# A convolution of the second tile's main channels on GpSimd in place of diagonal products on TensorE

### What is the reference?

```python
def reference(x, weight, moe_w_in, moe_w_out, moe2_w_in, moe2_w_out):
    w = softmax(weight)                                    # 8 heads x 7 taps
    x_unf = x_pad[:, arange(S)[:, None] + arange(7), :]    # causal window of 7 tokens
    x = einsum('hk,bskhg->bshg', w, x_unf)                 # per-channel convolution
    h = x @ moe_w_in;  x = (h * cos(h)) @ moe_w_out        # layer 1 ("A")
    h = maximum(x @ moe2_w_in, 0)
    return (h * h) @ moe2_w_out                            # layer 2 ("B")
```

### What was edited?

TensorE no longer makes the second tile's main sums. GpSimd does, in 13 operations of 128x512 elements: a product with the first tap, and for each of the six other taps a product into `y_side` and an addition to the sums in `conv`. They stand in GpSimd's program ahead of its weight loads, and each waits for the one before. ScalarE's `read(3)` and `split_x1_main(first)`, and through it VectorE's, wait for the last of them in place of TensorE's last product.

```diff
-        conv_pe = y["A"][:, 0, :]
         def main_sums(turn):
-            return conv_pe if turn.peeled and turn.i == 0 else conv_main
+            return conv_main
+            def next_main_taps():
+                pool.wait_ge(taps_step, 4)
+                pool.wait_ge(x1_hi, 1)
+                pool.wait_ge(x1_made, 1)
+                pool.wait_ge(x_next_loaded, 16)
+                sums = conv_parts[:, 0:2, :]
+                pool.tensor_scalar(sums, parts_next[:, 0:2, 0:HALF_TOK], taps[:, 0:1], None, ALU.mult)\
+                    .then_inc(next_tap_done, 1)
+                one = y_side[:, :].rearrange("p (s n) -> p s n", s=2)
+                pool.wait_ge(diag_made, K)
+                for k in range(1, K):
+                    pool.wait_ge(next_tap_done, k)
+                    pool.tensor_scalar(one, parts_next[:, 0:2, k:k + HALF_TOK], taps[:, k:k + 1], None, ALU.mult)\
+                        .then_inc(next_scaled, 1)
+                    pool.wait_ge(next_scaled, k)
+                    pool.tensor_tensor(sums, sums, one, ALU.add).then_inc(next_tap_done, 1)
+
+            next_main_taps()
             pool.wait_ge(late_lo, 2)
             layer2_up_high(0)
@@ TensorE
-            def main_taps():
-                pe.wait_ge(x_next_loaded, 16)
-                for k in range(K):
-                    mm = pe.matmul(conv_pe.rearrange("p (s n) -> p s n", s=2), diag[:, k, :],
-                                   parts_next[:, 0:2, k:k + HALF_TOK], start=k == 0, stop=k == K - 1)
-                mm.then_inc(conv_made, 1)
                         if turn.i == 0 and p == 2:
-                            main_taps()
-                        elif turn.i == 0 and p == 3:
+                            continue
+                        if turn.i == 0 and p == 3:
                             up_two(turn, (s - 1, s))
@@ ScalarE, read_h
-                        act.wait_ge(conv_made, 3)
+                        act.wait_ge(next_tap_done, K)
+                        act.wait_ge(conv_made, 2)
```

More of the change, by code:

```diff
@@ L249, in tile_program @@
         conv_made = sem("conv_made")
+        next_tap_done, next_scaled = sem("next_tap_done"), sem("next_scaled")
         filled = {k: sem(f"filled_{k}") for k in "AB"}
```

### What did one profiled run look like?

One profiled execution on the slowest core, in us unless ns is written; L12 is line 12 of the kernel. 1 busy time (PEld: TensorE's weight loads), 2 busy tenths in 40 slices (PEclk: granted clock), 3 DMA queues, 4 the chain that ended last, 5 costly groups with the idle time before them and its releaser, 6 DMA issues.

```text
span 2232.0 us, 46927 instructions
## 1 busy us (share of the span) xinstructions
PE 2225.9 (100%) x19511; PEld 2208.1 (99%) x19511; DVE 1762.8 (79%) x1801; ACT 1736.3 (78%) x1853; POOL 7.5 (0%) x14
## 2 busy tenths in 40 slices
PE   9999999999999999999999999999999999999999
PEld 7999999999999999999999999999999999999998
DVE  8987778877778777788777887778877778777773
ACT  8877778777787777877777777778777787777876
POOL 1000000000000000000000000000000000000000
PEclk9999999999999999999999999999999999999999
DMA  9000000000000000000000000000000000000000
GB/s 207 26 10 16 15 7 14 14 7 14 7 14 14 7 14 7 14 14 7 14 14 8 14 7 14 14 7 14 14 7 14 7 14 14 7 14 7 7 9 15
DMA packets 19327, 37.26 MB, mean 17 GB/s; under 512 B 4192, under 2 KB 7264, under 8 KB 19040
## 3 DMA queue, kind: packets, MB, share of 16 engines
q1 hardware_dynamic: 13648, 32.68, 4.9%
q0 software_dynamic: 5280, 3.93, 1.4%
q10 hardware_dynamic: 368, 0.20, 0.0%
HBM read 24.22 MB, written 12.58 MB: 16 GB/s over the span
## 4 chain that ended last, share of the span: by engine, by line
PE 99%; DVE 0%; DMA 0%; ACT 0%; issue 0%; DVEq 0%; ACTq 0%
PE h L431 10%; PE h L437 10%; PE h L433 10%; PE h L435 10%; PE y_A L493 5%; PE y_A L495 5%; PE y_B L491 5%; PE y_A L487 5%; PE y_A L489 5%; PE h L440 5%; PE y_A L491 5%; PE y_B L493 5%; PE y_B L495 5%; PE y_B L487 5%; PE y_B L489 5%; PE y_A L569 0%
## 5 line engine op out<-in xcount | busy, mean ns | idle before, releaser
L987 DVE TENSOR_TENSOR g_lo<-g,g_hi 128x1024 fp32r<-128x1024 f32 x512 | 625.2, 1221 | 270.0 <-ACT g_hi L672 268.7
L672 ACT ACTIVATE g_hi<-g 128x1024 fp32r<-128x1024 f32 x512 | 538.4, 1052 | 39.3 <-DVE g L983 38.0
L664 ACT ACTIVATE w<-w,quarter 128x1024 f32<-128x1024 f32 x256 | 295.6, 1155 | 288.6 <-DVE w L977 287.3
L487 PE MATMUL y_B<-g_hi,dn_lo_B 64*128 64x512 f32 x1000 | 386.4, 386 | 0.0
L489 PE MATMUL y_B<-g_hi,dn_hi_B 64*128 64x512 f32 x1000 | 386.0, 386 | 0.0
L491 PE MATMUL y_B<-g_lo,dn_hi_B 64*128 64x512 f32 x1000 | 384.7, 386 | 0.0
L487 PE MATMUL y_A<-g_hi,dn_lo_A 64*128 64x512 f32 x992 | 383.1, 386 | 0.0
L435 PE MATMUL h<-x_lo_A,up_hi_A 64*128 64x512 f32 x992 | 382.9, 386 | 0.0
L433 PE MATMUL h<-x_hi_A,up_lo_A 64*128 64x512 f32 x992 | 382.9, 386 | 0.0
L433 PE MATMUL h<-x_hi_B,up_lo_B 64*128 64x512 f32 x992 | 382.9, 386 | 0.0
L437 PE MATMUL h<-x_hi_B,up_hi_B 64*128 64x512 f32 x992 | 382.9, 386 | 0.0
(11 more groups left out here) (174 smaller groups left out, 6252.2 us busy)
## 6 DMA issues: line engine op xcount, KB each, us to landing
xt<-x SPq DMA_DIRECT2D x31, 393.0 KB, 3.0
out<-late SPq DMA_DIRECT2D x32, 256.0 KB, 2.1
out<-late SPq DMA_DIRECT2D x31, 128.0 KB, 2.3
late<-w_out SPq DMA_DIRECT2D x2, 1536.0 KB, 12.7
stage_in_side<-w_in SPq DMA_DIRECT2D x6, 256.0 KB, 6.5
stage_in_side<-w_in SPq DMA_DIRECT2D x2, 512.0 KB, 3.9
up_hi_B<-w_in POOLq DMA_DIRECT2D x2, 512.0 KB, 13.9
up_side_B<-w_in POOLq DMA_DIRECT2D x4, 256.0 KB, 17.4
```

Source lines behind the costliest of these rows:

```text
L487: mm = pe.matmul(sums[:, 0, :], dn_lo[kind][rows, c, :], hi, start=a, stop=False)
L672: act.activation(g_hi[:, s % RING, :, :], g[:, s % RING, :, :], ACT.Copy).then_inc(hi_made[kind], 1)
L987: dve.tensor_tensor(g_lo[:, r, :, :], g[:, r, :, :], g_hi[:, r, :, :].bitcast(F32), ALU.subtract).then_inc(lo_made[kind], 1)
```

### How fast was the old version?

| | |
|---|---|
| time, median of 3 | 2234.64 us (2234.18 to 2234.76) |
| the profiled execution | 2233.84 us, span 2232.0 us |
| TensorE matmul, weight load | 2225.9 us (100%), 2208.1 us (99%) |
| VectorE | 1762.8 us (79%) |
| ScalarE | 1736.3 us (78%) |
| GpSimd | 7.5 us (0%), all of it at the start |
| chain that ended last | TensorE 99% |
| granted TensorE clock | 1.00 |

### Faster or slower?

Slower: a run takes 0.72% more time than it did.

The changed kernel took 2250.11 us (median of 4, 2249.94 to 2251.38), the kernel before 2234.49 us (2234.18 to 2234.76): 15.6 us more, ratio 1.0072 (95% interval 1.0059 to 1.0085). The span of the profiled execution grew from 2232.0 to 2248.5 us. These spans differ by 16.5 us and not by 15.6, mainly because the profiled execution of the kernel before took 2233.84 us, 0.65 less than the median.

The account below looks back on a forecast made before the run. TensorE bounds the whole span, but ScalarE is slower where the change acts. Sums at 27.3 plus 6 to 12, about 36.5, are 12 us late; less 0.84, 11 us more, to 2246; forecast 2246.5 us, between 2236 and 2256.

Parts of the forecast that it names:

- TensorE's products: Fourteen diagonal matmuls between the first and next two layer-1 products: removing their 6.28 us returns at most 0.84 us.
- The wait: ScalarE's in-order read of the sums, at 24.57, stands until GpSimd's last operation, about 36.5: 12 us later.
- GpSimd's own time: Thirteen dependent GpSimd operations of 128x512, bounded by one and two times VectorE's rate: 6 to 12 us.
- The exclusion: GpSimd and VectorE exclude each other while VectorE is busy until 27.3, so sums come 6 to 12 us after that.
- The sign that the prediction went by: In the profile before, a VectorE operation of 0.69 us took 1.21 us beside a GpSimd instruction, read as a collision.
- Its own addition: Sums at 27.3 plus 6 to 12, about 36.5; 12 us late, less 0.84, moves the end 11 us, to 2246.

### Why was the prediction right in its direction and short in its size?

**The cause.** The change costs 15.6 us because ScalarE, which works in program order, stands still for 15.4 us in front of its read of the second tile's sums until GpSimd's last operation ends at 40.9 us, and TensorE behind it for 20.9. The chain's length sets the time: with three taps left out it ended 10.3 us earlier and the cost fell by 9.5 us; with thirteen fills of a buffer, which read nothing, in place of the operations it ended 5.1 us earlier, at 35.75, and the cost fell by 4.6 us, to 11.0.

**TensorE's products were free.** The prediction said that taking 6.28 us of products away gives back at most 0.84 us, because ScalarE is the slower engine there. That held, and no gain was measured: with the products left out and no replacement the kernel took 2234.6 us against 2233.8 (the difference is within its interval). TensorE resumed 1.0 us earlier, but at the lower clock level after 5.0 us without work, and lost about 2 us in the next ten pairs of products.

**The wait.** The prediction put the sums at GpSimd's end and moved ScalarE's read, and the end, with it. Right: the read moved by 16.3 us, the restart of TensorE by 15.4, the span by 16.5.

**The step that was mis-sized: GpSimd's own time.** The prediction bounded the thirteen operations by one and two times VectorE's rate, 6 to 12 us. Undisturbed they take 18.6 us: 1.26 us with two tensor inputs, 1.57 with one and a scalar per partition, where VectorE's rates halved to 512 columns are 0.61 and 0.35. The operation with one input was taken for the cheaper one and is the dearer. The Trainium skill (GPSIMD Engine Reference, Performance versus the Vector engine) gives 4497 ns for an addition of 2,048 columns; a quarter of it is an estimate of 1.12 us, near the 1.26 measured.

**The exclusion was too strict.** The prediction let the two engines exclude each other fully, which put 12.2 us ahead of the chain (from 15.1 to 27.3). The collision is real, but it lengthened GpSimd's chain by only 5.0 us, and VectorE's work by 4.3: the work that the two had done by 32.1 us is about 21 us of undisturbed operations in 16 us. The sign that the prediction went by was thin: one VectorE operation of 0.69 us took 1.21 beside the issue of a weight load on GpSimd. In the same trace another of 0.69 us, at 28.87, ran undisturbed beside such an issue:

```profile
28.76 1.57 POOL L378 DMA_DIRECT2D dn_hi_B<-w_out  x1
```

The Trainium skill (SBUF — State Buffer, Who interferes with whom) has a VectorE operation with two SBUF inputs contend with a GpSimd operation that reads SBUF, and not with one that only writes. The runs agree: beside the reading operations VectorE's product took 2.3 us, beside fills 1.22. The full blocking that the page states shows in some meetings and not in all: a VectorE operation with two inputs ran its usual 1.23 us inside GpSimd's first operation, which took 1.88 us instead of 1.57.

So two errors of about 10 and 7 us had opposite signs: the sums were put at 36.5 us and came at 40.9. The remainder is the start (16.16 instead of 15.1, since the samples landed later) and 1.2 us of pauses between dependent operations. That the forecast came within 4 us of the measured time is in good part luck. Its own addition is loose by some tenths too: 27.3 plus the middle of 6 to 12 is 36.3, and the forecast of 2246.5 us stands above the 2246 that it had added up, with no reason given.

**What was left out: the clock.** After 20.9 us without work TensorE's clock was granted at 0.5 and eight pairs of products took 3.54 us instead of 1.96. With idle products in the gap they took 1.94, and the kernel's loss was 14.7 instead of 15.6 us; that difference in time is not separated from the scatter.

**The collisions as a cost of their own.** In the change VectorE's delay is hidden, because VectorE stands idle 11.2 us behind the wait anyway; the collisions count there only by the 5.0 us that they add to GpSimd's chain. With the sums made by TensorE again, and GpSimd's thirteen operations kept with no one waiting for them, the kernel still lost 8.6 us: VectorE falls 4.8 us and more behind, TensorE waits for it three times (5.7 us) and runs 5 us at the lower clock. In that run VectorE goes on working, so the collisions last to 42 us instead of 32. The wait to 35.75 with few collisions costs 11.0 us, the collisions without the wait 8.6, the change 15.6: they overlap and do not add. The later weight loads cost nothing in the run without the wait.

### What carries over to other kernels?

Before moving work to an idle engine, look at the engine that will wait for it: with instructions in program order, a late operand stops everything behind it, wanted or not. An engine with nothing to do is not free either, if it shares a path with one that is full: GpSimd at work beside a VectorE that is 97% busy (18 to 36 us of the kernel before) cost 8.6 us even with nobody waiting. The rate of one engine is no bound for another: the thirteen operations took three times what VectorE's rates gave, and one row of GpSimd's own arithmetic would have shown it. And work on the engine that limits the whole kernel is not dear where that engine would otherwise wait.

### What did the runs show of the hardware?

GpSimd's product of 128x512 float32 values with a scalar per partition takes 1.57 us, longer than its addition of two tensors (1.26 us); a fill of 1,710 columns takes 1.53. Beside GpSimd at work, a VectorE operation of 0.69 us took up to 2.13 us even when GpSimd read nothing; one with two tensor inputs took 2.3 instead of 1.22 us beside GpSimd's additions, and 1.22 beside fills. TensorE, with 5.0 us between two groups of products, came back at half its clock (granted 0.50, ten pairs at 0.42 us instead of 0.227).
